# A pair's tails one and two steps earlier in the next pair of an attention and mixture-of-experts kernel

## What was changed

TensorE computes the two tails of a pair in steps 8 and 10 of the next pair; before, it did so in steps 10 and 11. VectorE reads them before its maximum in steps 9 and 11; before, it did so in step 11 and in step 0 of the pair after that. So the read of the second tail of the pair before the last stands in the last pair's step 11, and its call behind the last pair goes. The parameter `prev2` of VectorE's `pair` goes with it. What each tail waits for and computes stays as it was.

```diff
@@ VectorE
-            def pair(i, par, prev=True, prev2=True, prev_warm=True, warm=True, nxt=True, route=None):
+            def pair(i, par, prev=True, prev_warm=True, warm=True, nxt=True, route=None):
                 for t in range(TILES):
                     if t in (2, 5) and route is not None:
                         route(t // 3)
                     if nxt and t == UNITS + 2:
                         masks(i + 1)
-                    if prev and t == TILES - 1:
-                        tail(i - 1, 0)
-                    if prev2 and t == 0:
-                        tail(i - 2, 1)
+                    if prev and t in (TILES - 3, TILES - 1):
+                        tail(i - 1, t // (TILES - 1))
                     maximum(i, t)
@@ VectorE, the calls
-            pair(0, 0, prev=False, prev2=False, warm=False)
-            pair(1, 1, prev2=False, prev_warm=False)
+            pair(0, 0, prev=False, warm=False)
+            pair(1, 1, prev_warm=False)
...
             sums(PAIRS - 1, 1)
-            tail(PAIRS - 2, 1)
             tail(PAIRS - 1, 0, meanwhile=lambda: route_expert(2 * B - 2))
@@ TensorE, in pair
-                    if prev and t == TILES - 2:
+                    if prev and t == TILES - 4:
 
                         tail(i - 1, 0, [(s.bits_sbuf, i + 2)] if nxt else
                              [(s.tail_read, i * 2 - 2), (s.rows_ready, 2 * B - 2)])
-                    if prev and t == TILES - 1:
+                    if prev and t == TILES - 2:
                         tail(i - 1, 1, [(s.tail_read, i * 2 - 1)])
```

## What the kernel has to compute

```python
def _attn_ref(q, k, v, proj):        # q, k, v: 2 x 8 x 768 x 64 float32, proj: 64 x 6
    q_bucket, k_bucket = ...         # 6 sign bits of q @ proj and of k @ proj
    mask = q_bucket[:, :, :, None] == k_bucket[:, :, None, :]
    scores = np.where(mask, scale * np.matmul(q, k.transpose(0, 1, 3, 2)), -1000000000.0)
    attn = np.exp(scores - np.max(scores, axis=-1, keepdims=True))
    attn = attn / (np.sum(attn, axis=-1, keepdims=True) + 1e-09)
    return np.matmul(attn, v)

def _moe_ref(x, w_gate, w1, w2, capacity):   # x: 1536 x 512, 8 experts, F = 1024, capacity 384
    ...                                      # top-1 expert by x @ w_gate, first-come slots
    h = np.maximum(np.einsum('ecd,edf->ecf', disp, w1), 0.0)
    y = np.einsum('ecf,efd->ecd', h, w2)
    ...                                      # out[i] = gate * y of the token's slot
```

## Baseline

| | |
|---|---|
| median of 3 runs | 500.86 us (498.24 to 501.91) |
| profiled execution, its own time | 498.06 us |
| span of the profiled execution | 496.3 us |
| TensorE matmul busy | 461.8 us (93%) |
| VectorE busy | 334.3 us (67%) |
| ScalarE busy | 262.0 us (53%) |
| chain that ended last | TensorE 81%, VectorE 5%, ScalarE 4% |

### One profiled run, no edit

One profiled execution on the slowest core, in us unless ns is written; L12 is line 12 of the kernel. 1 busy time (PEld: TensorE's weight loads), 2 busy tenths in 40 slices (PEclk: granted clock), 3 DMA queues, 4 the chain that ended last, 5 costly groups with the idle time before them and its releaser, 6 DMA issues.

```text
span 496.3 us, 8777 instructions
## 1 busy us (share of the span) xinstructions
PE 461.8 (93%) x2988; PEld 355.2 (72%) x2989; DVE 334.3 (67%) x699; ACT 262.0 (53%) x550; POOL 40.7 (8%) x58
## 2 busy tenths in 40 slices
PE   5488899999999999999999868999999999999994
PEld 2176657667667676676767437898989898989893
DVE  2077676877777777778787475857667676868540
ACT  2066656756657656665656234645555464737330
POOL 7100000000000000000031040000000001010101
PEclk9979999999999999999999979999999999999997
DMA  5949355695656959737616037566574839294300
GB/s 134 200 105 214 75 122 125 188 216 144 155 141 191 192 147 322 164 129 164 198 67 234 1 128 255 181 235 224 190 268 147 310 106 347 99 332 112 134 1 29
DMA packets 59212, 83.44 MB, mean 168 GB/s; under 512 B 29935, under 2 KB 32751, under 8 KB 59184
## 3 DMA queue, kind: packets, MB, share of 16 engines
q1 hardware_dynamic: 56624, 75.55, 52.7%
q0 software_dynamic: 2560, 7.52, 4.4%
HBM read 47.24 MB, written 16.81 MB: 129 GB/s over the span
## 4 chain that ended last, share of the span: by engine, by line
PE 81%; DVE 5%; ACT 4%; SPq 3%; DMA 2%; issue 2%; POOL 1%; ACTq 0%; POOLq 0%; DVEq 0%
PE score_ps L1028 18%; PE score_ps L1043 18%; PE pv_ps L906 13%; PE score_ps L878 12%; PE pT_ps L891 11%; ACT probs L466 3%; PE prep_ps L848 2%; PE prep_ps L838 2%; PE prep_ps L923 1%; PE pT_ps L1013 1%; PE prep_ps L924 1%; SPq L268 1%; DVE one_negmax L619 1%; SPq L264 1%; DMA slots<-dispatch 1%
## 5 line engine op out<-in xcount | busy, mean ns | idle before, releaser
L619 DVE TENSOR_REDUCE one_negmax<-score_ps 128x1 f32<-128x768 f32 x96 | 91.5, 953 | 30.8 <-PE score_ps L878 30.2
L466 ACT ACTIVATE probs<-score_ps,exp_coef 128x768 f32<-128x768 f32 x96 | 95.4, 993 | 8.0 <-DVE exp_coef L622 7.4
L478 ACT ACTIVATE probsT<-pT_ps 128x384 f32<-128x384 f32 x96 | 47.3, 493 | 84.8 <-PE pT_ps L891 84.3
L891 PEld LDWEIGHTS pT_ps<-ident,probs 128*128 128x128 f32 x576 | 64.7, 140 | 33.1 <-issue 16.2
L891 PE MATMUL pT_ps<-ident,probs 128*128 128x128 f32 x576 | 81.2, 277 | 3.2 <-DVE probsT L632 3.0
L906 PE MATMUL pv_ps<-probsT,v_in 128*64 128x384 f32 x384 | 72.5, 499 | 0.7 <-ACT xT_half L486 0.7
L632 DVE COPY probsT<-pT_ps 128x384 f32<-128x384 f32 x96 | 53.3, 555 | 25.5 <-PE pT_ps L891 25.5
L878 PE MATMUL score_ps<-hi_mask 128*128 128x384 f32 x192 | 58.7, 387 | 11.9 <-DMA hi_mask<-mask_rows 7.3
L545 ACT ACTIVATE w_hi<-w_raw 128x512 fp32r<-128x512 f32 x64 | 40.0, 624 | 35.1 <-PE score_ps L1043 35.1
L1043 PE MATMUL score_ps<-w_hi,h_hi 128*128 128x512 f32 x128 | 51.0, 399 | 0.0
L1043 PE MATMUL score_ps<-w_hi,h_lo 128*128 128x512 f32 x128 | 50.5, 395 | 0.0
(11 more groups left out here) (131 smaller groups left out, 606.3 us busy)
## 6 DMA issues: line engine op xcount, KB each, us to landing
w_raw<-in_moe_w SPq DMA_DIRECT2D x16, 2048.0 KB, 8.5
dispatch<-zero_row SPq DMA_DIRECT2D x6, 1028.0 KB, 5.5
lo_hi<-low_high SPq DMA_DIRECT2D x15, 384.0 KB, 5.0
lo_hi<-high_low SPq DMA_DIRECT2D x15, 384.0 KB, 6.1
slots<-dispatch SPq DMA_DIRECT2D x8, 514.0 KB, 3.8
q_in<-in_q SPq DMA_DIRECT2D x32, 96.0 KB, 2.6
k_in<-in_k SPq DMA_DIRECT2D x16, 192.0 KB, 3.2
v_in<-in_v SPq DMA_DIRECT2D x8, 384.0 KB, 3.9
```

The source lines that it names most:

```text
L466: act.activation(probs[:, t % NP, :].rearrange("p (a c) -> p a c", a=2), score_ps[t % 2][:, :, 0:HALF], ACT.Exp, bias=exp_coef[:, t, 1:2], ...
L478: act.activation(probsT[:, j // JH, h, JH:J, (j % JH) * P:(j % JH + 1) * P], pT_ps[1][:, 0:HALF].rearrange("p (a c) -> p a c", a=JH), ACT. ...
L619: ve.tensor_reduce(one_negmax[:, t, 1:2], score_ps[t % 2][:, :, 0:HALF], AX.XY, ALU.max, negate=True).then_inc(s.max_done, 1)
L891: last = pe.transpose(pT_ps[bank_n][:, a * P:(a + 1) * P], probs[:, t % NP, kt * P:(kt + 1) * P], ident[:])
```

## Measured

The edit hardly moved the run time (-0.44%).

The changed kernel took 498.47 us (median of 16 runs, 496.82 to 502.54) against 501.28 us for the kernel before (median of 16 runs beside it, 498.24 to 502.4). The ratio is 0.9956 with a 95% interval of 0.9938 to 0.9974, so about 2.2 us less (1.3 to 3.1).

The account below looks back on a forecast made before the run. TensorE sets the pace in a pair, with short waits for other engines. From 500.86 us, six pairs' 2.0 us and a little for shorter boundary steps were taken off, giving 498.6 us, range 496.2 to 501.2.

Parts of the forecast that it names:

- the step held 0.19 us of waiting: Step 8 on TensorE: 1.80 us without values or tail, 0.19 us of it waiting for ScalarE's exponential.
- The price by kind of step: TensorE: a tail costs 0.46 us in an even step, 0.89 in step 11; moving one saves 0.43 a pair.
- The give-back at the boundary: Between pairs: about 0.1 us a pair given back to the exponential that step 1 then waits for.
- the forecast was 0.33: Each pair before the last: net gain of 0.33 us after the give-back to step 1's exponential.
- I forecast 2.0 us: Six pairs before the last: 6 x 0.33, 2.0 us gained.
- VectorE's reads: Step 9 on VectorE: 0.65 us free for a read whose larger part takes 0.56; little is pushed back.
- The rival in which the reads hand the 0.89 us back as waiting: Steps 9 and 11: reads delay maxima and exponentials, only step 8's 0.46 us stays, seven pairs: 504.1 us; no separate chance.
- The last pair: Last pair: tail removed after step 11 turns mostly into waiting, step 8 grows 0.46; 0.3 us gained to 0.2 lost.
- for shorter boundary steps: Boundary steps between pairs: a little more saved, stated without a size, on top of the 2.0 us.

Follow-up runs that it names:

- the late second read: Against the change, VectorE reads the second tail in step 0 of the pair after, as before; TensorE's tails stay in 8 and 10: 498.52 us, ratio 0.9953.

## Afterwards

### Why the prediction was right

**Where the gain comes from.** I forecast 498.6 us (range 496.2 to 501.2); the kernel took 498.47 against 501.28 before, a ratio of 0.9956 (0.9938 to 0.9974). The cause is that one of a pair's two tails left TensorE's stretch from step 11 to the end of the next pair's step 0, where almost nothing waits, for the stretch from step 7 to the end of step 8, where TensorE had been waiting for ScalarE. Steps 11 and 0 together fell from 5.54 to 4.74 us, steps 7 and 8 rose from 4.77 to 5.22; the balance is 0.35 us a pair. It is shown from both sides. With the tails in steps 8 and 11, or in 9 and 11, the time stayed at 500.82 and 501.18 us beside 500.54 for the kernel before; with them in 8 and 10, or in 7 and 9, it was 498.5 and 498.7. What the two fast ones share is that no tail stands between step 11 and step 1.

**How the wait is made.** The chain of waits of the kernel before, from step 7 to the scores of step 9 (start us, us, what):

```profile
201.21 0.82 PE pT_ps L891 x6
202.03 0.02 issue
202.05 0.04 ACT probsT L478
...
202.44 1.08 ACT probs L466 x2
203.53 0.04 issue
203.57 0.97 PE score_ps L878 x4
```

The transposes of step 7 end at 202.03. ScalarE then copies its half of them and only behind that computes the exponential of the same step, and the scores of step 9 wait for it until 203.57, since the two score buffers are used in turn. Until then TensorE has only the scores and transposes of step 8. How long it is held shows when the same two groups meet no wait, as in step 10 with the tails in 9 and 11. First the kernel before, then that one:

```profile
202.56 0.82 PE L891 MATMUL pT_ps<-ident,probs 128*128 128x128 f32 x6
203.57 0.62 PE L878 MATMUL score_ps<-hi_mask 128*128 128x384 f32 x2 [0.19 <-ACT probs L466]
```

```profile
208.69 0.82 PE L891 MATMUL pT_ps<-ident,probs 128*128 128x128 f32 x6
209.26 0.60 PE L878 MATMUL score_ps<-hi_mask 128*128 128x384 f32 x2
```

From the transposes to the next scores it is 1.01 us with the wait and 0.57 without; the whole step takes 1.80 us and 1.35. So 0.45 us stood free for a tail, which adds 0.91 us where nothing is free (step 9 with a tail took 3.88 us instead of 2.97). It costs 0.46. The prediction had the 0.46 from the rows, but said that the step held 0.19 us of waiting; with that a tail would have cost about 0.7. The other 0.26 us does not show as idle time: without a wait the scores start 0.25 us before the end that the profile gives the transposes (209.26 against 208.69 + 0.82), and idle time is counted from that end.

The Trainium skill, "Perfetto Trace Analysis", Identifying Performance Opportunities (Optimization Strategy), says that the same gap repeating on the engine that should be saturated can mean too little memory for the next tile, the number of buffers being one reason. The trace agrees so far: the gap came twice a pair, shown as 0.2 us each, twelve times between 60 and 245 us, and is a wait for one of two score buffers. A third buffer was not tried.

**The price by kind of step was the wrong rule.** I had put it as 0.46 us for a tail in an even step and 0.89 in step 11. Both numbers were right and the measured lengths repeated them, but it is not the step's kind that sets the price. A tail in step 9, a step with values, made that step 0.91 us longer and the next one 0.45 shorter (1.35 instead of 1.80 us). What counts is the stretch from the transposes of an odd step to the scores of the next odd one. Step 11's tail costs more because its stretch also holds the transposes of the next pair's preparation in step 0. They take 0.33 of the 0.45 us, so step 0 takes 1.68 and only about 0.11 is free: a tail costs 0.80 there.

**The give-back at the boundary held.** I gave back 0.1 us a pair to the exponential that step 1 waits for. Step 0 took 1.79 us instead of 1.68, and step 1 3.32 instead of 3.27. The end of that exponential (start us, us, engine, line, what), first before, then after:

```profile
213.29 0.20 ACT L466 ACTIVATION_READ_ACCUMULATOR probs<-score_ps,exp_coef 128x1 f32 x1
```

```profile
214.02 0.20 ACT L466 ACTIVATION_READ_ACCUMULATOR probs<-score_ps,exp_coef 128x1 f32 x1
```

The scores of step 1 started at 214.34 before, long after it, and at 214.27 after, 0.05 us behind it. From step 7 of the sixth pair to the end of step 1 of the seventh the change took 0.32 us less; the forecast was 0.33. Over the six pairs between the first and the last I forecast 2.0 us; profiles of kernels with the tails out of step 11 show 1.63 (the change), 1.91, 1.90, 1.92 and 1.89 (the four others).

**VectorE's reads cost nothing.** I had 0.65 us free for a read in step 9 and counted its larger part, 0.56. The read held VectorE for 0.89 us, and the maximum came 0.27 us later. Yet step 9 took 2.95 us, 0.02 less than before, so TensorE did not wait for it. The rival in which the reads hand the 0.89 us back as waiting (504.1 us) did not come. That moving the reads brought nothing either is shown by leaving the second read in step 0: 498.52 us, the same gain.

**The last pair held, at its low end.** I allowed it between 0.3 us gained and 0.2 lost. It took 31.49 us instead of 31.20 to its last transposes. Step 8 cost 0.46 and step 9 gave 0.02; step 11 to the last transposes gave only 0.26 (4.86 us instead of 5.12). The 0.11 that is left is step 0, the boundary's give-back, which the forecast had counted once for each of the six boundaries already. With the last pair alone put back, the stretch took 31.33 us in one profile, so the move there cost 0.16. The reason held: behind the last step 11 comes no preparation but the transposes of step 10's probabilities, which wait for VectorE's copy of step 9's. The tail had stood in that wait. Without it the chain runs through two copies of 0.57 us in a row, where it ran through one.

**What was luck.** The six pairs and the last together give 1.3 us in the profile of the change and 1.6 to 1.8 in those of the other kernels with the same gain; the measured 2.2 us has an interval of 1.3 to 3.1. The forecast came to 2.26 us less by adding 0.26 "for shorter boundary steps" to the 2.0. No row stood behind those, and no trace shows them. So 498.6 is nearer to the median than the terms of the trace bear out.

**What the profiles leave open.** In two of six boundaries of the change's profile step 11 took 3.13 and 3.36 us, not 2.95. At the second of them TensorE waited for the last mask rows. SyncE's issues of them, and the scores behind them:

```profile
141.49 6.92 SPq L268 DMA_DIRECT2D hi_mask<-mask_rows  x8
...
149.91 0.61 PE L875 MATMUL score_ps<-hi_mask 128*128 128x384 f32 x2 [0.17 <-DMA hi_mask<-mask_rows]
```

These scores started 1.50 us after SyncE had issued the last of the mask rows (148.41). In eight other boundaries, of four other kernels, it was 1.49 to 1.53 us, and in no boundary less. In the kernel before it was never less than 1.76: the shorter step 11 brought the boundary close to the mask rows. Issuing them ahead of the load of the values gave 2.95 us at every boundary and 498.03 us (ratio 0.9948, 0.9932 to 0.9965), which is not told apart from the change; the six pairs were no shorter by it. At the first of the two, 2.19 us after the last issue, the trace names nothing and the cause stays open.

### What to carry to other kernels

On an in-order engine price a piece of work by the stretch between two waits into which it falls, not by the step that carries its name: a tail of 0.91 us cost 0.46 us in a stretch with 0.45 us of waiting and 0.80 in one with 0.11. Before moving work, add each step to the one behind it, because a longer step may only shorten the next (3.88 and 1.35 us instead of 2.97 and 1.80). Measure a wait by the starts of the same groups with and without it, not by the idle time shown: 0.45 us stood behind an idle time of 0.19. Look at the peeled last iteration by itself: there the same move cost 0.16 us instead of gaining.

### What the runs showed of the hardware

A wait on TensorE is longer than the idle time that the profile shows. Without a wait the next group starts before the end that the profile gives the last one, 0.25 us before it with transposes ahead of scores (209.26 against 209.51), so a wait of 0.44 us showed as 0.19, and one of 0.41 at 149.91 us as 0.17. A shorter one shows nothing: at the boundary of 3.13 us the scores came 0.18 us late and no idle time is listed (start us, us, engine, line, what).

```profile
117.45 0.88 PE L888 MATMUL pT_ps<-ident,probs 128*128 128x128 f32 x6
118.26 0.61 PE L875 MATMUL score_ps<-hi_mask 128*128 128x384 f32 x2
```

The scores themselves are not slower behind a wait. The chain gives four of them 0.97 us there and 0.80 behind a tail, because behind a tail it counts them only from the tail's end. From the first of them to the values behind them it is 0.90 us in step 9 (203.57 to 204.47) and 0.88 in step 11 (208.80 to 209.68).

GpSimd's issue of the same scatter of rows took 0.96 us in some profiles and 1.50 in others, with the tails in either place. Of the last two issues both took 0.96 before, with the tails in 9 and 11 and with the last pair as before; both took 1.50 in the change, with the late second read, with the tails in 8 and 11 and in 7 and 9; with the values behind the masks the first took 1.50 and the second 0.96. Why is open. From the last transposes of the attention part to the first of the experts it was 24.31 us before and 25.48 after (276.41 to 300.72, 276.19 to 301.67), and 24.48 with the tails in 9 and 11. Together with the later start of the first scores this outweighs the gain of the attention part, so the change's profiled execution ended 0.5 us later, though its median is lower. The scatter of the change in its profile (start us, us, what); before, the two lines took 0.96 and 2.83 us:

```profile
292.57 1.50 POOL dispatch L403
...
294.37 3.49 DMA dispatch<-x_tok,row_u
```
